# An attention and mixture-of-experts kernel: weight chunks fetched and converted sooner, and the first rows in halves, where the experts open

## Chip, cores and metric

One core of one Trainium2 chip. The metric is the device time of one execution in microseconds; 530.26 us is the median of 3 runs of the kernel before (529.9 to 531.05).

## What is computed

The reference has three stages. A linear attention with the features exp(p) and exp(-p) runs over 4 batches, 8 heads, 576 positions and a head size of 64. A gated block follows: a causal convolution of 5 taps and a sigmoid give a gate, and the output is (gate * (x @ w_val)) @ w_out. Last comes a mixture of 8 experts over 2304 tokens of 512 columns, and this is the stage that the change touches:

```python
logits = np.einsum('bsd,de->bse', x, w_gate)
local_gate = 1.0 / (1.0 + np.exp(-np.einsum('bsd,de->bse', x, w_local).squeeze(-1)))
...
        fresh_e = int(np.argmax(logits[b, s]))
        if s == 0 or local_gate[b, s] < 0.5:
            e = fresh_e
        else:
            e = prev_e if prev_e >= 0 else fresh_e
...
        h = np.maximum(x[b, s] @ w1[e], 0.0)
        out[b, s] = p[e] * (h @ w2[e])
```

w1 is 512 x 1024 and w2 is 1024 x 512 for each expert, all in float32.

## The kernel before

Each engine has its own program, and the programs meet at semaphores. TensorE (PE) multiplies and transposes, ScalarE (ACT) and VectorE (DVE) read the results out of PSUM, GpSimd (POOL) scatters and stores rows through indirect DMAs, and SyncE (SP) issues the loads. In the page, "DVE x <- ACT y" means that DVE waited for ACT.

**Split operands.** Products in this part are made of three passes (`product`, L660 to L664). Each operand is held as a rounded high part and a low rest, and PE adds high by high, high by low and low by high. So every operand is made in two steps: ACT copies it into the high part, and DVE subtracts that from the whole, which gives the low part. For the rows of a tile these are `y_t` at L1151 and L1406, for the hidden layer `h_t` at L1177 and L1437, and for the weights `round_weights` (L1111) and `rest_of_weights` (L1264).

**Weights.** A chunk is 128 x 1024 values, 512 KB. An expert has 8 chunks, 4 of w1 and 4 of w2; chunks 0 to 7 belong to expert 0 and 8 to 15 to expert 1. They land in 12 places, `ring`, of which the first 4 are called `stage` in the trace. SP issues all 64 loads in one loop (L498 to L504), and `place_free` holds each back until its place is free: for chunks 4 to 11 that is when DVE has made the rest (`w_lo`) of the chunk four before. Two sets of row loads stand inside this loop. Ahead of chunk 8 is `load_first_rows` (L483 to L491), which waits until the gated rows are converted (`g_hi`, `g_lo`) and until as many scattered tiles have `arrived` as the first 128 rows of expert 0 need. Ahead of chunk 12 are `load_second_rows` and `load_few` (L463 to L470, L493 to L496), which wait until all 18 tiles have `arrived`.

**Before the experts.** PE multiplies 18 tiles of gated rows by w_out. ACT copies each result to `ytok` (L1125), and POOL scatters it to `sorted_rows` in HBM, ordered by expert (L592). POOL counts a scatter as arrived (`all_arrived`, L583) when its DMA is complete.

**A tile of an expert.** PE transposes 128 rows (`turn_y`, L875), multiplies them by w1 in two halves of 512 columns (`up`), transposes each half of the hidden layer (`turn_h`, L881) and multiplies by w2 (`down`). ACT applies the Relu (L1169), copies the transposes (L1177) and reads the rows of the next tile (`read_y`, L1146 to L1154: first the two meta columns, position and gate, then the 512 columns). After `read_y` of tile 1 and later it issues the load of the rows after that (L1143). DVE makes the low parts, copies the meta columns (`meta_cur`, L1440), makes the low part of the next rows (L1441) and scales the output (`o_sb`, L1450), which POOL stores (L612). The next `read_y` waits for `meta_cur`. Expert 0 has two tiles here, 0 and 1, and 18 tiles run in all. Up to 32 rows of an expert beyond whole tiles, the few rows, go through products of their own (L898 to L933).

**The opening.** After the last product with w_out, PE transposes the first rows (`turn_y(0)`, L994) and then makes 12 products of constants (`keep_going`, L769, L995; each float32 product shows as two matmuls in the trace). ACT reads the first rows with `read_y(0)` (L1156), DVE makes their low part (L1455), and expert 0 begins (L935).

**Conversions in tile 0.** The first tile of expert 0 is marked by `begins`. In it ACT converts five chunks of expert 1 (8 to 12) at its end, after `read_y(1)`, after a wait for all `arrived` tiles and after the two copies of the transposed few rows (L1179 to L1188). DVE makes their rests after the output of tile 0 (L1451 to L1452). The other three chunks, 13 to 15, follow after the tiles of expert 0 (L367).

Of the kernel before, what the change touches and what calls it, by code (L numbers as in the profile page):

```python
# [5 lines left out]
P = 128  # L6
F32 = mybir.dt.float32
F32R = mybir.dt.float32r
I32 = mybir.dt.int32
ALU = mybir.AluOpType  # L10
# [31 lines left out]
def attention_moe_kernel(nc, kq, v_aug, w_phi, w_val, conv_w, w_out, w_out_t, w_gl, w1, w2, out):  # L42
    B, S, C = out.shape
# [4 lines left out]
    CT = C // P  # L48
# [167 lines left out]
    with ctx:  # L216
# [7 lines left out]
        def sem(name):  # L224
            return ctx.enter_context(nc.semaphore(name))
# [59 lines left out]
        ht_ok = sem("ht_ok")  # L285
        o_ok = sem("o_ok")
        o_read = sem("o_read")
        meta_ok = sem("meta_ok")
        out_done = sem("out_done")
        o_free = sem("o_free")  # L290
# [22 lines left out]
        assert 4 + PADS <= PAIRS  # L313

        lg_pieces = [(kv_ps, slice(0, 512)), (num_ps[:, 0, :], slice(512, LGS))]
        lgt_ps = [num_ps[:, 1, :], proj_ps[0]]

        def last_pairs():
# [86 lines left out]
        def _(sp):  # L405
# [90 lines left out]
                sp.dma_start(ysl[:], sorted_rows[P:2 * P, :]).then_inc(slot_in, 16)  # L496

            for i in range(2 * CPU * E):  # L498
                if i == 2 * CPU:
                    load_first_rows()  # L500
                if i == 2 * CPU + STAGES:
                    load_second_rows()
                    load_few()
                load_chunk(i)  # L504
# [116 lines left out]
        def _(pe):  # L621
# [147 lines left out]
            def keep_going(count, x, w):  # L769

                for _ in range(count):
                    nc.tensor.matmul(kv_ps[:, 0:P], x[:], w[:], start=True, stop=True)
# [95 lines left out]
                    turn_logits()  # L868


            h_ps = [num_ps[:, 0, :], num_ps[:, 1, :]]
            th_ps = [proj_ps[0], proj_ps[1]]
            ty_ps, o_ps = turn_ps[0], turn_ps[1]

            def turn_y(t):  # L875
                pe.wait_ge(slot_in, t * 16 + 16)
                for c in range(CT):
                    ins = nc.tensor.transpose(ty_ps[:, c * P:(c + 1) * P], ysl[:, c * P:(c + 1) * P], ident[:])  # L878
                ins.then_inc(ty_ok, 1)
# [55 lines left out]
            def begin(e, t, fresh, few, _):  # L935

                up_w = wts[2 * e % UNITS]
                if few:
                    few_up(e)
                pe.wait_ge(yt_ok, t + 1)  # L940
                for c in range(CT):
                    up(e, up_w, fresh, 0, c)
                if few:
                    few_turn(e)
                up(e, up_w, fresh, 1, 0)
                up(e, up_w, fresh, 1, 1)
                if few:
                    few_down(e)

            def up(e, up_w, fresh, half, c):  # L950
                if fresh and half == 0:
                    pe.wait_ge(w_lo, 2 * CPU * e + c + 1)
                cols = slice(c * F + half * 512, c * F + (half + 1) * 512)
                ins = product(h_ps[half], [y_t[:, i, c, :] for i in range(2)], [up_w[:, i, cols] for i in range(2)],
                              c == 0, c == CT - 1)
                if c == CT - 1:
                    ins.then_inc(h_ok, 1)
# [33 lines left out]
                    turn_few()  # L991

            pe.wait_ge(y_read, TT - 1)
            turn_y(0)  # L994
            keep_going(12, ones, lower)  # L995
            def leave_out(e):
                if e >= 2:
                    pe.wait_ge(few_pe, 3 * (e - 1))
# [6 lines left out]
        def _(act):  # L1005
# [103 lines left out]
            def round_weights(i):  # L1109
                landed(act, i)  # L1110
                nc.scalar.copy(weight_chunk(i)[0], ring[ring_slot(i)]).then_inc(w_hi, 1)  # L1111
# [34 lines left out]
            def read_y(t):  # L1146
                act.wait_ge(ty_ok, t + 1)
                if not isinstance(t, int) or t >= 1:
                    act.wait_ge(meta_ok, t)
                nc.scalar.copy(meta_next[:], ysl[:, C:ROW]).then_inc(yt_copy, 1)  # L1150
                nc.scalar.copy(y_t[:, 0].rearrange("p c x -> p (c x)"), turn_ps[0][:]).then_inc(y_hi, 1)  # L1151
                if not isinstance(t, int) or t >= 1:
                    act.wait_ge(yt_copy, t + 1)
                    load_slots(t + 1)  # L1154

            read_y(0)  # L1156

            def tile_of(e, t, fresh, few, chunks):
                if few:
                    act.wait_ge(few_pe, of_few(e, FEW_UP))  # L1160
                    nc.scalar.activation(few_h[:], kv_ps[:, 0:F // GRP], ACT.Relu).then_inc(few_act, 1)
                if fresh and e >= 1:
                    act.wait_ge(o_ok, t)
                begins = fresh and e == 0
                for i in [] if begins else chunks[0:1]:
                    round_weights(i)
                for half in range(2):
                    act.wait_ge(h_ok, t * 2 + half + 1)
                    nc.scalar.activation(h_sb[:, half * 512:(half + 1) * 512], num_ps[:, half, :], ACT.Relu).then_inc(h_read, 1)  # L1169
                    if half == 0 and few:  # L1170
                        act.wait_ge(few_pe, of_few(e, FEW_TURNED))
                        nc.scalar.copy(few_ht[:], mix_ps[:, 0:F // GRP]).then_inc(few_act, 1)
                    if half == 0 and not begins:
                        for i in chunks[1:2]:
                            round_weights(i)
                    act.wait_ge(th_ok, t * 2 + half + 1)
                    nc.scalar.copy(h_t[:, 0, half * 4:(half + 1) * 4, :].rearrange("p k x -> p (k x)"),  # L1177
                                   proj_ps[half][:]).then_inc(h_hi, 1)
                read_y(t + 1)  # L1179
                if begins:  # L1180
                    act.wait_ge(arrived, TT)
                    for s, bank in enumerate([kv_ps, mix_ps]):
                        act.wait_ge(few_turned, s + 1)
                        nc.scalar.copy(few_y[:, s, :, :].rearrange("p c x -> p (c x)"), bank[:]).then_inc(few_y_ok, 1)
                    for i in chunks[0:2]:
                        round_weights(i)
                for i in chunks[2:5]:
                    round_weights(i)  # L1188

            def leave_out(e):  # L1190
# [8 lines left out]
        def _(dve):  # L1199
# [202 lines left out]
                    rest_of_weights(t - POOL_LO)  # L1402

            def rest_of_y(t):
                dve.wait_ge(y_hi, t + 1)
                V.tensor_tensor(y_t[:, 1].rearrange("p c x -> p (c x)"), turn_ps[0][:],  # L1406
                                y_t[:, 0].rearrange("p c x -> p (c x)").bitcast(F32), ALU.subtract).then_inc(yt_ok, 1)

            def prepare_few():

                spare = absmax[:, 0:E]
                dve.wait_ge(few_meta_in, 16 * GRP)
                V.tensor_copy(spare, few_meta[:, :, 0].bitcast(I32)).then_inc(few_prep, 1)
                dve.wait_ge(few_prep, 1)
                V.tensor_scalar(spare, spare, float(GRP), group[:, 0:1], ALU.mult, ALU.add).then_inc(few_prep, 1)
                dve.wait_ge(few_prep, 2)
                V.tensor_copy(few_to[:], spare).then_inc(few_prep, 1)
                V.memset(few_o[:], 0.0).then_inc(few_prep, 1)
                dve.wait_ge(few_prep, 4)
# [7 lines left out]
            def tile_of(e, t, fresh, few, chunks):  # L1427
                begins = fresh and e == 0
                for i in [] if begins else chunks[0:1]:
                    rest_of_weights(i)  # L1430
                for half in range(2):
                    if half == 1 and not begins:
                        for i in chunks[1:2]:
                            rest_of_weights(i)
                    dve.wait_ge(h_hi, t * 2 + half + 1)
                    parts = [h_t[:, i, half * 4:(half + 1) * 4, :].rearrange("p k x -> p (k x)") for i in range(2)]
                    V.tensor_tensor(parts[1], proj_ps[half][:], parts[0].bitcast(F32), ALU.subtract).then_inc(ht_ok, 1)  # L1437
                dve.wait_ge(yt_copy, t + 1)
                dve.wait_ge(o_free, t + 1)
                V.tensor_copy(meta_cur[:], meta_next[:]).then_inc(meta_ok, 1)  # L1440
                rest_of_y(t + 1)  # L1441
                if begins:
                    prepare_few()
                if few:
                    scale_few(e)
                for i in [] if begins else chunks[2:5]:
                    rest_of_weights(i)
                dve.wait_ge(meta_ok, t + 1)
                dve.wait_ge(o_ok, t + 1)
                V.tensor_scalar(o_sb[:], turn_ps[1][:], meta_cur[:, 1:2], None, ALU.mult).then_inc(o_read, 1)  # L1450
                for i in chunks[0:5] if begins else []:  # L1451
                    rest_of_weights(i)  # L1452

            dve.sem_inc(o_read, 1)
            rest_of_y(0)  # L1455
            def leave_out(e):
                if e >= 2:
                    dve.wait_ge(few_o_ok, e - 1)
# [59 lines left out]
```

## Time and profile before

| | before |
|---|---|
| median of 3 runs | 530.26 us (529.9 to 531.05) |
| profiled execution, span | 528.5 us |
| profiled execution, own time beside the span | not given by the page |
| PE busy | 509.0 us, 96% of the span |
| DVE, ACT, POOL busy | 304.2, 262.1, 220.2 us |
| DMA | 75.34 MB, 143 GB/s on average |

The span runs from the first to the last instruction of one profiled execution; a run's time is that of an execution without the profiler's view. Busy times are averages over stages with different limits, so the table says which engine is occupied, and only the rows further down say what each wait costs. All times in rows are counted from the start of the span. A matmul row's duration includes its way through the array, so that the distance between two starts, and not the duration, is what one costs. In this kernel SP's loads run on the queue that the profile calls q1, ACT's on q10 and POOL's on q0.

### The profile page before, as it was taken

The numbers are of one execution on the slowest core, as the hardware profiler recorded it, in microseconds if no ns is written. First come the engines' busy times: TensorE is split into PE (matmuls) and PEld (weight loads), VectorE is DVE, ScalarE is ACT, GpSimd is POOL, SyncE is SP. The second block draws the span as 40 slices with busy tenths as digits, with TensorE's granted clock in tenths as the row PEclk, the third lists the DMA queues.
The fourth block names the chain that finished last, engine by engine and source line by source line (L and its number), as shares of the span: only waits on it lengthen the run. The fifth ranks groups of instructions, "written<-read, shape, count | busy, mean of one in ns | idle before, by whom it ended". The sixth has DMA issues, their size and how long they took to land. (4 is left out here: it accounts for less than half of the span.)

```text
span 528.5 us, 13344 instructions
## 1 busy us (share of the span) xinstructions
PE 509.0 (96%) x5386; PEld 431.4 (82%) x5386; DVE 304.2 (58%) x492; ACT 262.1 (50%) x450; POOL 220.2 (42%) x224
## 2 busy tenths in 40 slices
PE   6998999999999999999998999999999999999993
PEld 5897999999999998678886777888887777888872
DVE  5686878889887654386515657522375568522231
ACT  3565676676785331553625556322555557422330
POOL 3079999999999950437610011001101102100001
PEclk9999999999999999999999999999999999999998
DMA  8465474655500000007579398211382876111101
GB/s 290 143 226 189 138 233 149 211 182 151 190 32 1 1 1 0 1 1 241 219 249 340 107 338 317 89 40 40 101 296 53 346 287 257 41 40 41 54 24 44
DMA packets 31351, 75.34 MB, mean 143 GB/s; under 512 B 4159, under 2 KB 4415, under 8 KB 31296
## 3 DMA queue, kind: packets, MB, share of 16 engines
q1 hardware_dynamic: 25600, 60.37, 33.9%
q0 software_dynamic: 3104, 9.46, 4.6%
q10 hardware_dynamic: 2592, 4.74, 3.1%
q8 instruction: 39, 0.64, 0.5%
q14 instruction: 16, 0.13, 0.1%
HBM read 57.46 MB, written 17.55 MB: 142 GB/s over the span
## 5 line engine op out<-in xcount | busy, mean ns | idle before, releaser
L568 POOL TENSOR_TENSOR gate<-gate,tap 128x576 f32<-128x576 f32 x64 | 93.2, 1456 | 5.3
L612 POOL DMA_INDIRECT out_rows<-o_sb,meta_cur x18 | 18.6, 1034 | 151.9 <-DVE o_sb L1450 151.9
L1437 DVE TENSOR_TENSOR h_t<-pair_ps,h_t 128x512 fp32r<-128x512 f32 x36 | 24.9, 690 | 88.4 <-ACT h_t L1177 88.4
L662 PE MATMUL turn<-wts,h_t 128*128 128x512 f32 x144 | 60.0, 417 | 0.7 <-issue 0.7
L662 PE MATMUL num_ps<-wts,y_t 128*128 128x512 f32 x144 | 59.5, 413 | 1.1 <-PEq L999 1.1
L663 PE MATMUL turn<-wts,h_t 128*128 128x512 f32 x144 | 57.0, 396 | 0.0
L663 PE MATMUL num_ps<-wts,y_t 128*128 128x512 f32 x144 | 56.9, 395 | 0.0
L664 PE MATMUL turn<-wts,h_t 128*128 128x512 f32 x144 | 56.8, 395 | 0.0
L664 PE MATMUL num_ps<-wts,y_t 128*128 128x512 f32 x144 | 56.8, 395 | 0.0
L1211 DVE TENSOR_REDUCE absmax<-pair_ps 128x8 f32<-128x1024 f32 x31 | 38.0, 1225 | 28.9 <-PE pair_ps L671 28.8
L1169 ACT ACTIVATE h_sb<-num_ps 128x512 f32<-128x512 f32 x36 | 21.6, 599 | 65.7 <-PE num_ps L664 65.7
L564 POOL TENSOR_SCALAR tap<-x_t,conv_sb 128x576 f32<-128x576 f32 x64 | 52.7, 823 | 0.0
L1012 ACT ACTIVATE q_phi<-turn 128x512 f32<-128x512 f32 (+1 forms) x96 | 40.3, 497 | 14.4 <-PE turn L637 13.2
L1264 DVE TENSOR_TENSOR wts<-ring,wts 128x1024 fp32r<-128x1024 f32 x36 | 42.4, 1218 | 1.0 <-ACT wts L1111 1.0
L710 PE MATMUL kv_ps<-v_sb,k_phi 128*64 128x65 f32 (+1 forms) x1152 | 40.7, 228 | 1.7 <-issue 1.7
L1177 ACT CAST h_t<-pair_ps 128x512 fp32r<-128x512 f32 x36 | 21.1, 587 | 42.3 <-PE pair_ps L885 42.3
L710 PEld LDWEIGHTS kv_ps<-v_sb,k_phi 128*64 128x64 f32 x1152 | 38.4, 137 | 4.4 <-issue 4.4
L1220 DVE TENSOR_TENSOR shifted<-pair_ps,absmax 128x1024 f32<-128x1024 f32 x31 | 37.9, 1224 | 2.5
L1039 ACT ACTIVATE k_phi<-shifted 128x1152 f32<-128x1152 f32 x32 | 35.5, 1157 | 7.8 <-DVE shifted L1220 7.4
L1264 DVE TENSOR_TENSOR wts<-stage,wts 128x1024 fp32r<-128x1024 f32 x28 | 33.4, 1218 | 10.1 <-issue 6.7
L606 POOL DMA_INDIRECT out_rows<-few_o,few_to x7 | 8.4, 1194 | 73.3 <-DVE few_o L1425 50.2
L662 PE MATMUL pair_ps<-xs,wval_hi 128*128 128x288 f32 x128 | 37.8, 296 | 0.0
(212 smaller groups left out, 1119.6 us busy)
## 6 DMA issues: line engine op xcount, KB each, us to landing
ring<-in_w SPq DMA_DIRECT2D x36, 512.0 KB, 7.1
stage<-in_w SPq DMA_DIRECT2D x28, 512.0 KB
kq_t<-in_kq SPq DMA_DIRECT2D x15, 576.0 KB, 6.2
sorted_rows<-padrow SPq DMA_DIRECT2D x9, 771.0 KB, 5.7
v_sb<-in_v_aug SPq DMA_DIRECT2D x16, 325.0 KB, 3.3
ysl<-sorted_rows ACTq DMA_DIRECT2D x18, 257.0 KB
wout_t<-in_w_out_t SPq DMA_DIRECT2D x1, 1024.0 KB, 8.7
wval_sb<-in_w_val SPq DMA_DIRECT2D x1, 1024.0 KB, 10.1
```

What stands on the lines that cost most here:

```text
L564: nc.gpsimd.tensor_scalar(into, src, conv_sb[:, c, t:t + 1], 0.0, ALU.mult, ALU.add).then_inc(conv_step, 1)
L568: nc.gpsimd.tensor_tensor(g, g, tap[:, t % 2, :], ALU.add).then_inc(conv_step, 1)
L662: nc.tensor.matmul(dst, x[0], w[0], start=first, stop=False)
L663: nc.tensor.matmul(dst, x[0], w[1], start=False, stop=False)
L664: return nc.tensor.matmul(dst, x[1], w[0], start=False, stop=last)
L710: ins = nc.tensor.matmul(kv_ps[a * HALF:(a + 1) * HALF, f * 2 * KVW + cols.start:f * 2 * KVW + cols.stop], k_phi[:, at, f * FEAT + a * HAL ...
L1012: ins = nc.scalar.activation(q_phi[:, f, at:at + w, :].rearrange("p s x -> p (s x)"), turn_ps[min(j, 1)][:, 0:w * P], ACT.Exp, scale=sign)
L1039: nc.scalar.activation(k_phi[:, at:at + G, f * FEAT:(f + 1) * FEAT], shifted[:, at:at + G, :], ACT.Exp, scale=sign).then_inc(k_phi_ok, 1)
L1211: nc.vector.tensor_reduce(absmax[:, at], src, AX.X, ALU.max, apply_absolute_value=True).then_inc(maxed, 1)
L1220: nc.vector.tensor_tensor(shifted[:, at, :], src, absmax[:, at].unsqueeze(2).to_broadcast([P, w, FEAT]), ALU.subtract).then_inc(shifted_ok, 1)
L1264: nc.vector.tensor_tensor(lo, whole, hi.bitcast(F32), ALU.subtract).then_inc(signal, 1)
L1437: V.tensor_tensor(parts[1], proj_ps[half][:], parts[0].bitcast(F32), ALU.subtract).then_inc(ht_ok, 1)
```

## The change

- SP issues chunks 8 to 11 ahead of the first rows. First rows, second rows and few rows then stand together ahead of chunk 12.
- The first rows are transposed into two PSUM banks, two column blocks each. ACT and DVE make high and low part of each half in turn, and the two meta columns are copied behind them. PE begins expert 0 when the first half is ready and waits for the second half before the third column block.
- 5 products of constants are made instead of 12.
- In tile 0, ACT waits for all `arrived` tiles and converts chunks 8, 9 and 10 before it reads the rows of tile 1; chunks 11 and 12 stay behind the few rows. DVE makes the rests of chunks 8 and 9 before it copies `meta_cur`, that of chunk 10 before it scales the output, and those of 11 and 12 after it.

```diff
@@ -313,6 +315,7 @@
         lg_pieces = [(kv_ps, slice(0, 512)), (num_ps[:, 0, :], slice(512, LGS))]
+        first_y_ps = [turn_ps[0], mix_ps]
         lgt_ps = [num_ps[:, 1, :], proj_ps[0]]
...
@@ -496,9 +499,8 @@
             for i in range(2 * CPU * E):
-                if i == 2 * CPU:
+                if i == 2 * CPU + STAGES:
                     load_first_rows()
-                if i == 2 * CPU + STAGES:
                     load_second_rows()
                     load_few()
                 load_chunk(i)
...
@@ -868,6 +870,14 @@
+            def turn_first_y():
+                pe.wait_ge(slot_in, 16)
+                for c in range(CT):
+                    bank = first_y_ps[2 * c // CT]
+                    at = c % (CT // 2) * P
+                    ins = nc.tensor.transpose(bank[:, at:at + P], ysl[:, c * P:(c + 1) * P], ident[:])
+                ins.then_inc(ty_ok, 1)
+
...
@@ -937,8 +947,10 @@
-                pe.wait_ge(yt_ok, t + 1)
+                pe.wait_ge(y0_ok if fresh and e == 0 else yt_ok, t + 1)
                 for c in range(CT):
+                    if fresh and e == 0 and c == CT // 2:
+                        pe.wait_ge(yt_ok, 1)
                     up(e, up_w, fresh, 0, c)
...
@@ -991,8 +1003,8 @@
             pe.wait_ge(y_read, TT - 1)
-            turn_y(0)
-            keep_going(12, ones, lower)
+            turn_first_y()
+            keep_going(5, ones, lower)
...
@@ -1153,7 +1165,16 @@
-            read_y(0)
+            def read_first_y():
+
+                act.wait_ge(ty_ok, 1)
+                for half in range(2):
+                    cs = slice(half * CT // 2, (half + 1) * CT // 2)
+                    nc.scalar.copy(y_t[:, 0, cs].rearrange("p c x -> p (c x)"),
+                                   first_y_ps[half][:, 0:CT // 2 * P]).then_inc(y0_hi, 1)
+                nc.scalar.copy(meta_next[:], ysl[:, C:ROW]).then_inc(yt_copy, 1)
+
+            read_first_y()
...
@@ -1176,15 +1197,16 @@
+                if begins:
+                    act.wait_ge(arrived, TT)
+                    for i in chunks[0:3]:
+                        round_weights(i)
                 read_y(t + 1)
                 if begins:
-                    act.wait_ge(arrived, TT)
                     for s, bank in enumerate([kv_ps, mix_ps]):
                         act.wait_ge(few_turned, s + 1)
                         nc.scalar.copy(few_y[:, s, :, :].rearrange("p c x -> p (c x)"), bank[:]).then_inc(few_y_ok, 1)
-                    for i in chunks[0:2]:
-                        round_weights(i)
-                for i in chunks[2:5]:
+                for i in chunks[3:5] if begins else chunks[2:5]:
                     round_weights(i)
...
@@ -1402,7 +1424,7 @@
             def rest_of_y(t):
-                dve.wait_ge(y_hi, t + 1)
+                dve.wait_ge(y_hi, t)
...
@@ -1435,12 +1457,15 @@
+                for i in chunks[0:2] if begins else []:
+                    rest_of_weights(i)
                 dve.wait_ge(yt_copy, t + 1)
                 dve.wait_ge(o_free, t + 1)
                 V.tensor_copy(meta_cur[:], meta_next[:]).then_inc(meta_ok, 1)
                 rest_of_y(t + 1)
                 if begins:
                     prepare_few()
+                    rest_of_weights(chunks[2])
...
@@ -1448,11 +1473,20 @@
                 V.tensor_scalar(o_sb[:], turn_ps[1][:], meta_cur[:, 1:2], None, ALU.mult).then_inc(o_read, 1)
-                for i in chunks[0:5] if begins else []:
+                for i in chunks[3:5] if begins else []:
                     rest_of_weights(i)
 
+            def rest_of_first_y():
+
+                for half in range(2):
+                    dve.wait_ge(y0_hi, half + 1)
+                    cs = slice(half * CT // 2, (half + 1) * CT // 2)
+                    V.tensor_tensor(y_t[:, 1, cs].rearrange("p c x -> p (c x)"), first_y_ps[half][:, 0:CT // 2 * P],
+                                    y_t[:, 0, cs].rearrange("p c x -> p (c x)").bitcast(F32),
+                                    ALU.subtract).then_inc(yt_ok if half else y0_ok, 1)
+
             dve.sem_inc(o_read, 1)
-            rest_of_y(0)
+            rest_of_first_y()
```

## Rows read from the trace of the kernel before

**Rows 1.** The page's first line.

```profile
span 528.5 us, 13344 instructions
```

**Rows 2.** Waits of PE, 255 to 345 us (us in total, times, longest us).

```profile
PE pair_ps L885 <- ACT h_sb L1169: 1.8, 1, 1.8
```

**Rows 3.** Stretches (us, then busy us of PE to POOL, PEclk, DMA share, GB/s).

```profile
345.00:520.00 175.00, 173.86 (x1065) 138.43 (x1063) 77.34 (x102) 75.17 (x119) 18.89 (x18) 1.00 0.36 124
289.00:291.00 2.00, 0.19 (x2) 0.11 (x2) 2.00 (x2) 1.84 (x3) 0.00 (x0) 1.00 0.96 356
```

**Rows 4.** Timeline of the opening (start us, us, engine, line, what; [idle before]).

```profile
267.93 0.60 PE L878 MATMUL turn<-ident,ysl 128*128 128x128 f32 x4
...
268.36 2.84 PE L772 MATMUL kv_ps<-lower,ones 128*128 128x128 f32 x24
268.61 0.20 ACT L1150 COPY meta_next<-ysl 128x2 f32<-128x2 f32 x1
268.70 0.59 ACT L1151 CAST y_t<-turn 128x512 fp32r<-128x512 f32 x1
269.32 0.69 DVE L1406 TENSOR_TENSOR y_t<-turn,y_t 128x512 fp32r<-128x512 f32 x1 [6.15 <-ACT y_t L1151]
...
270.96 0.48 PE L662 MATMUL num_ps<-wts,y_t 128*128 128x512 f32 x1
```

**Rows 5.** Timeline of the stall in tile 1 of expert 0.

```profile
284.64 0.48 PE L662 MATMUL num_ps<-wts,y_t 128*128 128x512 f32 x1
...
285.50 3.90 ACT L1111 CAST wts<-stage 128x1024 fp32r<-128x1024 f32 x4
...
288.69 0.40 PE L664 MATMUL num_ps<-wts,y_t 128*128 128x512 f32 x1
...
290.24 0.61 ACT L1169 ACTIVATE h_sb<-num_ps 128x512 f32<-128x512 f32 x1
...
290.90 0.66 PE L885 MATMUL pair_ps<-ident,h_sb 128*128 128x128 f32 x4 [1.81 <-ACT h_sb L1169]
```

**Rows 6.** Line L1161: duration ns min/median/max, first and last start us.

```profile
L1161 ACT ACTIVATE few_h<-kv_ps x4: 373/384/385, 301.4 to 505.1; 128x256 f32<-128x256 f32 x4
```

**Rows 7.** Timeline of ACT at the end of tile 0, and of DVE's rests.

```profile
278.70 0.59 ACT L1177 CAST h_t<-pair_ps 128x512 fp32r<-128x512 f32 x1 [0.82 <-PE pair_ps L885]
...
282.64 0.19 ACT L1150 COPY meta_next<-ysl 128x2 f32<-128x2 f32 x1 [3.35 <-PE turn L878]
...
286.59 4.63 DVE L1264 TENSOR_TENSOR wts<-stage,wts 128x1024 fp32r<-128x1024 f32 x4 [1.08 <-ACT wts L1111]
```

**Rows 8.** Timeline of SP: its DMA issues.

```profile
264.13 0.34 SPq L491 DMA_DIRECT2D ysl<-sorted_rows  x1
...
275.97 0.33 SPq L496 DMA_DIRECT2D ysl<-sorted_rows  x1
...
278.88 6.37 SPq L461 DMA_DIRECT2D ring<-in_w  x8
```

**Rows 9.** Timeline of DVE before the opening.

```profile
261.34 1.23 DVE L1264 TENSOR_TENSOR wts<-stage,wts 128x1024 fp32r<-128x1024 f32 x1 [0.42 <-ACT wts L1111]
262.49 0.68 DVE L1264 TENSOR_TENSOR gs<-gate,gs 128x512 fp32r<-128x512 f32 x1
```

**Rows 10.** Stretches of one microsecond around the first rows' load.

```profile
264.00:265.00 1.00, 1.00 (x6) 0.82 (x5) 0.00 (x0) 0.00 (x0) 0.91 (x1) 1.00 0.00 0
...
269.00:270.00 1.00, 1.00 (x11) 1.00 (x11) 0.68 (x1) 0.29 (x1) 0.45 (x1) 1.00 1.01 385
```

**Rows 11.** Timeline of POOL: the last scatter.

```profile
269.55 0.96 POOL L592 DMA_INDIRECT sorted_rows<-ytok,pos_i  x1 [1.84 <-ACT ytok L1125]
```

**Rows 12.** Timeline: ACT's load of tile 2's rows, and their use.

```profile
282.86 0.40 ACTq L1143 DMA_DIRECT2D ysl<-sorted_rows  x1
...
292.79 0.60 PE L878 MATMUL turn<-ident,ysl 128*128 128x128 f32 x4
```

**Rows 13.** DMA queues, 290 to 291 us (packets, MB, share of 16 engines).

```profile
q10 hardware_dynamic: 4, 0.01, 1.6%
```

More of the change, by code:

```diff
@@ L287, in attention_moe_kernel @@
         o_read = sem("o_read")
+        y0_hi = sem("y0_hi")
+        y0_ok = sem("y0_ok")
         meta_ok = sem("meta_ok")
```

## The prediction

> **What bounds the kernel now.** The sum below is made against the span on the page [rows 1]. I read the waits of TensorE (PE) next, from 255 to 345 us, where the experts open: the long one is 1.8 us, before the transposes of L885, released by ScalarE's (ACT's) `h_sb` [rows 2]. Then the stretches: from 345 to 520 us PE is busy for 173.86 of 175.00 us [rows 3], so a microsecond that PE saves near 270 us should arrive at the end as a microsecond.
>
> The timeline of the opening shows a second loss, which no wait reports because PE is kept busy in it [rows 4]. The first rows are transposed from 267.93. ACT copies the two meta columns (268.61) and then the whole `y_t` (268.70 to 269.29); VectorE (DVE) ends the low part at 270.01. The first product of expert 0 starts only at 270.96, because 24 constant matmuls, begun at 268.36, fill 2.84 us (0.118 us each). So 0.95 us is filler after the operands were ready, and the 1.65 us before that hide the chain of copies.
>
> The timeline of the stall [rows 5] shows why ACT is late: tile 1 of expert 0 begins at 284.64, ACT converts five weight chunks from 285.50, and only then, at 290.24, does the Relu that PE waits for. Eighteen products start from 284.64 to 288.69, 0.24 us apart; one such step later, at 288.93, the transposes could start. They start at 290.90: a loss of 1.97 us.
>
> **The change, part by part, on PE's path.**
>
> *First rows in halves, five constant products.* Five calls instead of twelve remove 14 of the 24 matmuls: the filler ends at 268.36 + 10 x 0.118 = 269.54. The chain: the first half is copied where the meta copy stood, at 268.61. A 128x256 ACT operation out of PSUM takes 0.38 us [rows 6], against 0.59 for 128x512, so it ends at 268.99. The half subtraction on DVE is not in the trace. It lies between half of the 0.69 of a 128x512 one and all of it, 0.35 to 0.69; I take ACT's proportion, 0.38/0.59 of it, 0.45. ACT's end to DVE's start is 0.03 (269.29 to 269.32); for DVE's end to PE I allow twice that. So PE may start at 268.99 + 0.03 + 0.45 + 0.06 = 269.53, just as the filler ends: 269.55. Gain 270.96 - 269.55 = **1.41 us**; bounds 1.19 (DVE half 0.69, start 269.77) and 1.42 (the filler then ends last). The second half costs an ACT and a DVE instruction more; they run while PE works on the first six products (6 x 0.24 = 1.4 us, to 270.9), and its operand is ready near 269.9; without that cover, what lies beyond 270.9 would be PE's. The halves lie in two PSUM banks, so ACT reads one while DVE reads the other. The meta copy moves behind both; DVE needs it some 10 us later.
>
> *Three conversions sooner.* ACT ends its `h_t` copy of tile 0 at 279.29 and then has nothing until 282.64, when the transposes of the next rows are there [rows 7]. Three conversions at 0.95 us (four take 3.90, overlapping by 0.1) fit: shifted by the 1.41 of the opening they run from 277.8 to 280.75, and the next rows' transposes come at 281.2. On DVE the rests of chunks 8 and 9 (four take 4.63) now stand ahead of the copy of `meta_cur`. They run from 278.9 to 281.25, so `meta_cur` is written at 281.4, and ACT's read of the next rows, which waits for it, starts 0.15 us later than it could. Meta copy and `y_t` on ACT, 0.7, and the rest on DVE, 0.7, then end at 282.85; PE wants tile 1 at 284.64 - 1.41 = 283.23. That is a cover of 0.4 us, the thinnest in this account: each tenth beyond it is a tenth on PE. The rest of chunk 10 stands ahead of `o_sb`, which is ready at about 285.3; the store of GpSimd (POOL) and PE's next down products (289.7) wait for it, and have the time.
>
> Two conversions, chunks 11 and 12, stay behind the few-rows copies: 285.50 - 1.41 = 284.1 to 286.0. The Relu's input is ready at 283.23 + 12 x 0.24 + 0.15 = 286.25, so it ends near 286.85, and PE comes to its transposes at 288.93 - 1.41 = 287.5. The wait goes whole: **1.97 us**, bounds 0.3 (chunk 12, the first of the ring issued at 278.88, lands as late as 287, and conversion, Relu and handover then end at 289.2) and 1.97. What is late next on PE is then nothing in the waits listed.
>
> ACT's wait for all `arrived` rows moves ahead of the conversions and of the read of the next rows, which queue behind it. In the trace that count is complete by 275.97, when SyncE (SP), which waits for it too, issues the second rows [rows 8]; ACT comes to it at 277.85. Cost nothing, with 1.9 us to spare.
>
> *Chunks 8 to 11 ahead of the first rows.* The same 4 issues of about 0.5 us each move past SP's waits for the gated rows, and SP stops instead for the rests of chunks 4 to 7, of which the last ends at 262.57 [rows 9]; first and second rows queue behind that. SP's release for the first rows, a DVE subtraction, ends only at 263.17, so these still go at about 264.13. The conversions do not need the early fetch: the trace has these chunks issued right after the first rows, and ACT's first conversion comes at 277.8. So this part is worth nothing by itself; bounds -1.1 (first rows late, below) and 0. It empties the queues later: from 265 on they run full in the trace [rows 10], and the last scatter, issued at 269.55 [rows 11], shares them with these four chunks. The first rows, of the same size, took at most 3.8 us from issue to PE's use; at that pace the count would be complete near 273.4, and second rows, few rows and chunks 12 to 18 follow it, up to 2.5 us sooner. PE waits for none of them now.
>
> One rule of the Trainium skill speaks against this part: "DMA: Bandwidth & Descriptors", section "Queues, rings and completion order", says that a DMA engine takes the descriptors of one queue in the order of their ring. By it the first rows stand behind all of chunk 11, and it is a mechanism for the first rival. No row of this trace shows it: the first rows had nothing ahead of them in SP's queue.
>
> **Sum.** 1.41 + 1.97 = 3.38. Against the span of 528.5 that gives 525.1. The page gives no own time for the profiled execution beside its span; the median of the three runs shown, 530.26, stands 1.76 above it, and I leave that difference as it is: 530.26 - 3.4 = **526.9 us**. A measurement can tell about 0.2% of this kernel, 1.06 us, from no change; the three runs lie from 529.9 to 531.05.
>
> **Rivals.**
> 1. *First rows land late.* PE transposes them at 267.93 without a wait, 3.8 us after the issue, and nothing covers a delay. Chunk 11 is 128 rows of 4 KB, 512 KB; at 385 GB/s [rows 10] it is 1.4 us of the queues. Issued at 262.65, with 0.9 us or more from issue to first bytes (issue at 264.13, share 0.00 until 265), it is out by 265, when the rows' own bytes begin: no loss. If chunk 10 lags too, the rows come up to 1.4 later, at worst all of it on PE; I price 1.1: 2.3 gained, 528.0 us. Chance 0.08.
> 2. *Rows of tile 2 late.* ACT's own load for them, issued at 282.86, is used by PE at 292.79 [rows 12], and packets of ACT's queue still run after 290 [rows 13], beside ring chunks issued from 278.88. After the change PE wants these rows at 289.4. If the chunks do not move sooner, the load ends no sooner than now, PE waits up to 1.5 us, and 1.9 are left: 528.4 us. For it: the load is visibly slowed. Against it: if the arrival is sooner, less weight is queued ahead of it. Chance 0.12. The Trainium skill, "DMA: Bandwidth & Descriptors", section "Queues, rings and completion order", also says that a DMA engine alternates between queues packet by packet. By that, as an estimate, 0.26 MB at half of 385 GB/s would be in within 2.5 us, by 285.4, and this rival could not be; the trace disagrees.
> 3. *Slower than before.* ACT now stops at the arrival count before it converts and before it reads the next rows. Place: 277.85 us. Price: every microsecond that the count is late, beyond the 0.4 of cover, is one of PE's. It decides from 277.85 + 0.4 + 3.4 = 281.7, that is if scatters beside chunks 8 to 11 come in 5.7 us later than now; at 7 us late the time is 531.6. For it: scatters and these chunks now share the engines from 255 to 265. Against it: the last scatter sets the count, and it loses that company. Chance 0.03.
> 4. *It does not do what it says.* "Ahead" is 1.9 us for the last of the four chunks, since they wait for rests; and ACT's two remaining conversions can still be the last thing before the Relu, if chunk 12 lands late. With half of the stall left: 527.9; with all of it: 528.9. Chance 0.07.
>
> PE's granted clock is no rival: it is 1.00 in the stretch in which PE works 0.19 of 2.00 us [rows 3], and I expect no longer gap.
>
> **How the numbers follow.** The forecast has 0.70, at 526.9. The range takes rivals 1 and 2 and half of 4 in at the top, 528.5, and goes at the bottom 0.8 below the sum, which is the spread of the runs about their median: 526.1. Faster by over 0.2% is under 529.2: the forecast with rivals 1, 2 and 4 has 0.97; I move 0.05 of it to causes that I have not listed and that would take most of the gain: 0.92 faster, 0.05 same, 0.03 slower.
>
> **What would show each step.** Right: the first product of L662 on `num_ps` near 269.5, with ten constant matmuls before it; three conversions on ACT before the next rows' meta copy; no wait of PE for `h_sb` near 287; the low part of tile 1's `y_t` done before 283.2; second rows issued before 275. Wrong: a wait of PE at L878, for the first rows (rival 1) or for those of tile 2 (rival 2); ACT idle before its first early conversion (rival 3); the Relu of tile 1 still right behind a conversion, with PE idle (rival 4). A gain under 1.8 us or over 4 would mean that this account of two losses is wrong, above all that what PE saves here does not reach the end.

## The result, and the profile after

The changed kernel's median is 528.13 us (526.9 to 529.79, 15 runs) beside 530.89 us for the kernel before in the same comparison (529.59 to 533.06, 15 runs). The ratio is 0.9949, with a 95% interval from 0.9936 to 0.9961: 2.7 us faster by the ratio, where 526.9 us and 3.4 us were forecast. A second comparison, told below, gave 0.9979 (0.9959 to 0.9999); the experiments show in part why the gain is not steady.

The span of the changed kernel's profiled execution on its page, against [rows 1]:

```profile
span 525.7 us, 13303 instructions
```

The waits of PE from 255 to 345 us in the changed kernel, in the columns of [rows 2]:

```profile
PE num_ps L665 <- issue: 1.1, 1, 1.1
PE turn L878 <- DMA ysl<-sorted_rows: 0.8, 1, 0.8
```

The 1.8 us for the Relu is gone. A wait of 0.8 us for the load of the first rows is there in its place. (The 1.1 us lies where an expert begins; before has one of 1.1 us there too.)

The timeline of the changed kernel's opening, which answers to [rows 4]:

```profile
267.39 0.40 PE L666 MATMUL turn<-wout_hi,gs 128*128 128x512 f32 x1
268.61 0.41 PE L878 MATMUL turn<-ident,ysl 128*128 128x128 f32 x2 [0.82 <-DMA ysl<-sorted_rows]
268.86 0.38 PE L878 MATMUL mix_ps<-ident,ysl 128*128 128x128 f32 x2
269.08 1.28 PE L774 MATMUL kv_ps<-lower,ones 128*128 128x128 f32 x10
270.16 0.50 PE L664 MATMUL num_ps<-wts,y_t 128*128 128x512 f32 x1
...
269.28 0.37 ACT L1173 CAST y_t<-turn 128x256 fp32r<-128x256 f32 x1 [0.86 <-PE mix_ps L878]
...
269.68 0.42 DVE L1484 TENSOR_TENSOR y_t<-turn,y_t 128x256 fp32r<-128x256 f32 x1 [6.81 <-ACT y_t L1173]
270.02 0.41 DVE L1484 TENSOR_TENSOR y_t<-mix_ps,y_t 128x256 fp32r<-128x256 f32 x1
```

The last product with w_out starts at 267.39, and the transposes could follow 0.23 us later. They start 1.22 later, 0.98 us late. From the transposes on all is as forecast: ACT's half takes 0.37, DVE's 0.42, and the ten constants end where the first half is ready. The first product starts 2.77 us after the last one with w_out; in the kernel before it is 3.27 (267.69 to 270.96).

The timeline around tile 1 in the changed kernel, which answers to [rows 5, 7]:

```profile
278.41 2.94 ACT L1123 CAST wts<-stage 128x1024 fp32r<-128x1024 f32 x3
282.02 0.19 ACT L1162 COPY meta_next<-ysl 128x2 f32<-128x2 f32 x1 [0.67 <-DVE meta_cur L1464]
...
285.61 1.06 ACT L1123 CAST wts<-ring 128x1024 fp32r<-128x1024 f32 x1
286.94 0.60 ACT L1190 ACTIVATE h_sb<-num_ps 128x512 f32<-128x512 f32 x1 [0.28 <-PE num_ps L666]
...
282.73 0.69 DVE L1428 TENSOR_TENSOR y_t<-turn,y_t 128x512 fp32r<-128x512 f32 x1 [0.80 <-ACT y_t L1163]
...
283.86 0.48 PE L664 MATMUL num_ps<-wts,y_t 128*128 128x512 f32 x1
...
288.14 0.60 PE L895 MATMUL pair_ps<-ident,h_sb 128*128 128x128 f32 x4
```

The three conversions fit before the next rows. The low part of tile 1's rows is ready at 283.42, 0.44 us before PE wants it at 283.86. ACT now waits 0.28 for PE before the Relu, and the transposes come at 288.14, one step after the last product.

SP's issues in the changed kernel, which answer to [rows 8]:

```profile
254.47 8.16 SPq L464 DMA_DIRECT2D stage<-in_w  x4
263.85 0.33 SPq L494 DMA_DIRECT2D ysl<-sorted_rows  x1
272.49 0.33 SPq L499 DMA_DIRECT2D ysl<-sorted_rows  x1
...
275.40 9.06 SPq L464 DMA_DIRECT2D ring<-in_w  x8
```

The first rows go out 0.3 us sooner than before by the clock of the span, and so does everything else there, as the stretches before 260 were 0.3 shorter in this execution. All rows have arrived by 272.49, 3.5 us sooner than in [rows 8].

**Where the time went.** Executions differ by tenths, and sometimes by 2 to 3 us, before the experts open. Three of the profiles (e1, e8, e11) reach the last product with w_out 2.2 to 2.5 us later than that of before. Near 45 us, in the first stage, PE waits 2.0 to 2.2 us in them, and then the clock granted to TensorE is at half for 3.2 us and more; the other profiles wait 0.8 to 1.7 us there and keep the full clock. This is the stretch after that wait in e8 (us, busy us of PE to POOL, granted clock, DMA share, GB/s):

```profile
45.30:48.50 3.20, 3.20 (x59) 3.18 (x55) 0.14 (x1) 0.00 (x0) 3.12 (x3) 0.50 0.03 8
```

The change has no part in that stage. So I measure from the start of the last product with w_out in three parts: A to the first product of expert 0, B from there to the first few-rows product of expert 1, C to the start of the last product of all. Each number is a difference of two starts in PE's timeline of that run's trace. In the kernel before A begins, and B ends, with these:

```profile
267.69 0.40 PE L664 MATMUL turn<-wout_hi,gs 128*128 128x512 f32 x1
...
299.35 1.93 PE L909 MATMUL kv_ps<-stage,few_y 128*32 128x256 f32 x32
```

In the changed kernel B ends with this:

```profile
296.54 1.93 PE L919 MATMUL kv_ps<-stage,few_y 128*32 128x256 f32 x32
```

| run | A | B | C | sum |
|---|---|---|---|---|
| before | 3.27 | 28.39 | 220.23 | 251.89 |
| the change | 2.77 | 26.38 | 220.28 | 249.43 |
| the change again (e12) | 4.92 | 26.80 | 220.26 | 251.98 |
| rows first (e1, e11) | 1.80, 1.81 | 26.41, 26.38 | 220.39, 220.59 | 248.60, 248.78 |
| two ahead (e2, e10) | 1.81, 1.81 | 26.37, 26.37 | 220.25, 220.25 | 248.43, 248.43 |
| three ahead (e8) | 1.81 | 26.40 | 220.67 | 248.88 |
| fetch only (e3) | 4.08 | 28.40 | 220.27 | 252.75 |
| opening only (e4) | 1.81 | 29.98 | 220.27 | 252.06 |
| conversions only (e5) | 3.27 | 26.38 | 220.22 | 249.87 |
| no filler (e6) | 2.23 | 26.37 | 220.24 | 248.84 |
| whole rows (e7) | 2.29 | 26.40 | 220.25 | 248.94 |
| rows on ACT's queue (e9) | 2.68 | 26.39 | 220.24 | 249.31 |

The change takes 0.50 from A and 2.01 from B. The forecast had 1.41 and 1.97. C differs by 0.05 between the two, so what PE saves here reaches the end. The sums differ by 2.46 us; the spans of the two profiles differ by 2.8, and 0.30 of that lies ahead of the last product with w_out, where PE's program is the same in both.

### The profile page after: what moved, and what is told of

It is laid out like the page before. It is cut to its first block and busy times, and to the rows that moved or that the text cites. A ratio compares the mean times of both kernels' runs of the same rounds, so it can differ in the third digit from the quotient of the medians.

```text
span 525.7 us, 13303 instructions
## 1 busy us (share of the span) xinstructions
PE 507.9 (97%) x5372; PEld 430.0 (82%) x5372; DVE 304.4 (58%) x493; ACT 262.2 (50%) x451; POOL 220.4 (42%) x224
```

## The experiments

Each ratio is to the kernel before, run in the same comparison, and each time is a median. The quoted paragraph is what was expected before the run.

Theory A: the first rows come late because chunks 8 to 11 are fetched ahead of them and fill the DMA engines. Theory B: they are late for another reason, the scatters.

**e1, rows first.** The change, with the first rows ahead of chunk 8 again.

```diff
+                if i == 2 * CPU + 0:
+                    load_first_rows()
                 if i == 2 * CPU + STAGES:
-                    load_first_rows()
                     load_second_rows()
                     load_few()
```

> The change, but the first rows are again issued ahead of chunk 8, the chunks behind them. Theory A (the first rows come late because chunks 8 to 11 stand ahead of them and share the engines): no wait at the first rows' transposes, first product of expert 0 about 0.9 us sooner than in the changed kernel, and the whole 3.4 us under the kernel before (ratio 0.9936), unless rival 2 takes some back. Theory B (the rows are late for another reason, the scatters): the wait of 0.8 us stays, 2.7 under before (0.9949). Rival 2 (rows of tile 2 late, once the chunks go later): a wait of PE at the transposes near 290 of up to 1.5 us, and only 1.9 to 2.7 under before.

Ratio 0.9936 (0.9924 to 0.9949), 527.19 us. PE's timeline at its opening:

```profile
270.15 0.40 PE L667 MATMUL turn<-wout_hi,gs 128*128 128x512 f32 x1
270.38 0.38 PE L879 MATMUL turn<-ident,ysl 128*128 128x128 f32 x2
...
271.95 0.50 PE L665 MATMUL num_ps<-wts,y_t 128*128 128x512 f32 x1
```

The transposes follow after 0.23 us, without a wait, and A is 1.80: theory A. (Loads and products are both 2.5 us later in this profile; from issue, at 266.60, to transposes it is 3.8 us, as in the kernel before.) All rows arrive late again (SP issues the second rows at 278.38, 8.2 us after 270.15; in the change it is 5.1), and there is no wait at the rows of tile 2: rival 2 falls, and the sooner arrival is worth nothing.

**e2, two ahead.** The same edit with `2 * CPU + 2`: chunks 8 and 9 ahead, 10 and 11 behind.

> The change, but only chunks 8 and 9 ahead of the first rows, 10 and 11 right behind them. Theory A, with chunks 10 and 11 (in at 267 and 267.8 in the changed kernel) as the ones in the way: rows in time, first product 0.9 us sooner, 3.4 us under before, and no wait for the rows of tile 2, as half of the weight is out of the way. If any fetch ahead delays the rows: a wait of 0.3 to 0.8 us stays and 2.6 to 3.1 are gained. Theory B: 2.7, as the change.

Ratio 0.9957 (0.994 to 0.9973), 527.89 us from 6 runs. The trace gives A = 1.81 and the smallest sum in the table. The runs spread from 526.3 to 529.39, so the ratio alone doesn't tell it from the change.

**e3, fetch only.** The kernel before with only the change in SP's loop.

> The kernel before with one part of the change: chunks 8 to 11 ahead of the first rows. Theory A: PE waits about 0.9 us for the first rows, the 12 constant products follow in full, and the kernel is slower than before by 0.9 us (ratio 1.0017). Theory B: no new wait, within 0.1% of before. In both, all rows have arrived about 3 us sooner than before, and no wait of PE goes with that.

Ratio 1.0027 (1.0008 to 1.0046), 531.83 us: this part by itself makes the kernel slower. PE's timeline shows the place:

```profile
267.11 0.40 PE L663 MATMUL turn<-wout_hi,gs 128*128 128x512 f32 x1
268.12 0.63 PE L877 MATMUL turn<-ident,ysl 128*128 128x128 f32 x4 [0.62 <-ACT ytok L1124]
268.59 2.84 PE L771 MATMUL kv_ps<-lower,ones 128*128 128x128 f32 x24
271.19 0.48 PE L661 MATMUL num_ps<-wts,y_t 128*128 128x512 f32 x1
```

The transposes are 0.78 us late, and A is 4.08, 0.81 more than before. The trace puts this wait down to ACT's `ytok`, but that copy runs only after the product at 267.11 and does not hold these transposes in any run with timely rows. The load itself was issued at 263.56 and landed 4.4 us later, at 268.0, just before the transposes: it is the same wait as the changed kernel's.

**e4, opening only.** The kernel before with halves and 5 constants.

> The kernel before with one part of the change: first rows in halves and 5 constant products; fetch order and tile 0 as before. By the account of the prediction 1.4 us under before (ratio 0.9974), first product of expert 0 near 269.5, and the wait of 1.8 us for the Relu of tile 1 unchanged. A rival: the chain of halves is no shorter than the filler was, and the gain is 0.5, as in the changed kernel.

Ratio 0.9974 (0.9961 to 0.9987), 529.53 us: 1.4 us, as expected. A is 1.81, a gain of 1.46. But B is 1.59 longer than before, and the timeline and the stretch show something that I had ruled out:

```profile
288.65 1.01 PE L896 MATMUL pair_ps<-ident,h_sb 128*128 128x128 f32 x4 [1.80 <-ACT h_sb L1191]
289.32 0.78 PE L665 MATMUL num_ps<-wts,y_t 128*128 128x512 f32 x1
289.89 0.63 PE L666 MATMUL num_ps<-wts,y_t 128*128 128x512 f32 x1
290.32 0.63 PE L667 MATMUL num_ps<-wts,y_t 128*128 128x512 f32 x1
```

```profile
288.65:292.10 3.45, 3.45 (x11) 2.76 (x12) 2.16 (x3) 0.59 (x1) 0.00 (x0) 0.52 0.88 360
```

After the wait of 1.80 us, the granted clock is 0.52 for 3.45 us, the 1.2 GHz level with an edge, and products start 0.43 apart instead of 0.23. After the same wait of 1.8 in the kernel before the clock stayed at 1.00, and so it did in e3. The stretch in [rows 3] ends with that wait; this one follows it in the kernel before:

```profile
290.90:294.30 3.40, 3.40 (x22) 2.91 (x22) 2.06 (x3) 1.19 (x2) 0.00 (x0) 1.00 0.60 242
```

**e5, conversions only.** The kernel before with the conversions and rests of tile 0 moved as in the change.

> The kernel before with one part of the change: three conversions ahead of the read of tile 1's rows, and the rests moved with them; fetch order and opening as before. By the account of the prediction the wait for the Relu of tile 1 goes, 2.0 us under before (ratio 0.9963). From the opening-only run, where the wait of 1.8 us was followed by 3.4 us at a granted clock of 0.50 and 1.6 us more: if that happens in part of the runs of before too, the median gain is more, 2.0 to 2.8. A rival: conversions that early hold back the rows of tile 1, and PE waits before tile 1, so that under 1.5 is gained.

Ratio 0.9958 (0.9942 to 0.9973), 528.42 us, 2.2 us. B falls by 2.01, A stays. The three conversions end at 281.97, the read of tile 1's rows starts at 282.63, and PE does not wait. Opening (1.46) and stall (2.01) are separate and add up: 3.47, which is what the two-ahead runs show (251.89 - 248.43 = 3.46).

**e6, no filler.** Two ahead, and the line `keep_going(5, ones, lower)` taken out.

> Two chunks ahead of the first rows as in the second run, and no constant products at all. Theory: with 5 of them the filler ends where the chain of the first half ends (both at 269.0 in that run), so leaving them out changes the start of the first product by under 0.1 us: same time as with 5 (3.0 to 3.5 us under before). Rival: without them PE is idle for 1.1 us and its granted clock falls, as after the 1.8 us wait of the opening-only run; then the first products are 0.43 apart and some 1.6 us are lost.

Ratio 0.9923 (0.9902 to 0.9944), 527.17 us from 4 runs. PE waits 1.08 us and the clock stays at 1.00:

```profile
270.43 0.47 PE L665 MATMUL num_ps<-wts,y_t 128*128 128x512 f32 x1 [1.08 <-DVE y_t L1484]
```

From transposes to first product it is 1.70 us, against 1.58 in e2, so the constants cost nothing here, and one profile without them shows no lower clock. A is 2.23, 0.42 more than in e2: 0.30 of it because in this execution the transposes were late, with two chunks ahead, and 0.12 from there to the first product.

**e7, whole rows.** Two ahead, 5 constants, but one bank, one copy and one subtraction for the first rows.

```diff
-                for half in range(2):
-                    cs = slice(half * CT // 2, (half + 1) * CT // 2)
-                    nc.scalar.copy(y_t[:, 0, cs]...
+                nc.scalar.copy(y_t[:, 0].rearrange("p c x -> p (c x)"), turn_ps[0][:]).then_inc(y0_hi, 1)
```

> Two chunks ahead as in the second run, 5 constant products, but the first rows whole: one bank, one copy of 0.59 on ACT, one subtraction of 0.69 on DVE. If the halves earn what the chain says, the first product comes 0.47 us later (0.59 + 0.69 against 0.38 + 0.43), 2.28 instead of 1.81 after the last product with w_out, and 2.9 to 3.0 of the gain is left. Rival: the halves earn nothing, as their second operations hold the first products up; then no difference in that distance.

Ratio 0.9951 (0.9932 to 0.997), 528.4 us. A is 2.29: the halves are worth 0.48 of the opening's 1.46, as reckoned, and the shorter filler the other 0.98.

**e8, three ahead.** `2 * CPU + 3` in SP's loop.

> The change with chunks 8, 9 and 10 ahead of the first rows and 11 right behind them. Theory A by size: with all four ahead the rows are 0.98 us late, with two none; chunk 11 alone is 1.3 us of the queues, so with three the rows are 0 to 0.3 late and 3.1 to 3.4 are gained. Rival: what delays them is the whole traffic from 255 on, chunk 10 as much as 11: 0.4 to 0.9 late, 2.5 to 3.0 gained.

Ratio 0.9949 (0.9931 to 0.9966), 528.64 us from 6 runs: by the ratio 2.7 us under before, 0.4 less than the 3.1 at least that theory A expected, with an interval that takes both theories in. In its profile the rows are in time (A = 1.81) and C is 0.44 longer, for which I have no cause. How the lateness grows with the number of chunks isn't settled: 0, 0, 0 and 0.3 late in the four profiles with two (e2, e7, e10, e6), 0 in one with three.

**e9, rows on ACT's queue.** The change with all four ahead, but ACT issues the first rows. `load_first_rows` moves from SP's program into ACT's.

```diff
...
+                if t == TT - 3:
+                    load_first_rows()
```

> The change with all four chunks ahead, but the first rows loaded from ACT's queue instead of SP's, at the same time (near 264 us, between ACT's copies for the sixteenth and seventeenth tile; the place allows only inputs that need 10 arrived tiles or fewer, as these do). Ring theory: the rows are late because they stand behind chunks 10 and 11 in SP's own queue; from another queue they are in by 267 and PE does not wait, last product with w_out to first product 1.8 instead of 2.77, 3.4 us under before (ratio 0.9936). Sharing theory: the 16 engines are full from 263 to 267 whatever the queue, and the load is late by 0.5 to 1.5 us as in the changed kernel, or more, as ACT's load of tile 2's rows was; ratio 0.994 to 0.997.

Ratio 0.999 (0.9971 to 1.001), 530.03 us. ACT issues at the same time, and PE's transposes are as late as in the change:

```profile
263.80 0.40 ACTq L1124 DMA_DIRECT2D ysl<-sorted_rows  x1
```

```profile
267.46 0.40 PE L655 MATMUL turn<-wout_hi,gs 128*128 128x512 f32 x1
268.59 0.41 PE L867 MATMUL turn<-ident,ysl 128*128 128x128 f32 x2 [0.74 <-ACT ytok L1134]
```

The ring theory does not explain the lateness: the rows are 0.90 late out of a queue in which nothing stands ahead of them. What is left is the traffic of the other queues, as the sharing theory has it. The packets of ACT's queue (q10) show that the load also begins late. It has none until 266; from 266 to 267 it has these (packets, MB, share of 16 engines), 89 of its 144:

```profile
q10 hardware_dynamic: 89, 0.17, 46.9%
```

That is 2.2 us after the issue. In the kernel before, SP's queue moves its first packets 0.9 to 1.2 us after the issue at 264.13 (none until 265 [rows 10], 21 by 265.3). In what way the other transfers hold back the start of a load whose own queue is empty, no run here shows. The Trainium skill, "DMA: Bandwidth & Descriptors", section "Issuing engines are not separate DMA queues", says that DMAs of SP, ACT and GpSimd run on the same 16 engines and interleave, whoever issues them. This run agrees in so far as the load comes no sooner for being issued by ACT. The median is 0.6 us above the changed kernel's in the same comparison (e12, 529.44), and the ratio misses the 0.994 to 0.997 that was expected. The runs also reach 533.42 us: that one has a mean granted clock of 0.989, where the profiled run, 527.44 us, has 0.996.

**e10, e11, e12: three orders on one chip.** Two ahead and rows first once more, beside the changed kernel itself.

> Two chunks ahead of the first rows, once more, beside the changed kernel. If the rows' lateness is what the change loses, this is about 0.9 us under the changed kernel, 3.4 under before (0.9936), less by some tenths in executions in which the rows are a little late (0.3 us in one profile so far).

> First rows ahead of all four chunks, once more, beside the changed kernel. Rows in time in every execution, so 0.8 to 1.0 us under the changed kernel and 3.4 under before (0.9936), if the later arrival of all rows (278 instead of 272) still costs PE nothing.

> The changed kernel itself, beside the three above on one chip: 2.5 to 2.8 us under before (0.9947 to 0.9953), the first rows 0.7 to 1.0 us late.

Two ahead 527.17 us, 0.994 (0.9916 to 0.9963); rows first 528.56 us, 0.994 (0.9916 to 0.9963); the change 529.44 us, 0.9979 (0.9959 to 0.9999). The change gained less than the 2.5 us that was expected of it, 1.1 by the ratio and 1.5 between the medians. Its second profile shows an execution in which it gains nothing. PE's timeline, then three stretches (us, busy us of PE to POOL, PEclk, DMA share, GB/s):

```profile
267.24 0.40 PE L666 MATMUL turn<-wout_hi,gs 128*128 128x512 f32 x1
269.49 0.46 PE L878 MATMUL turn<-ident,ysl 128*128 128x128 f32 x2 [1.85 <-DMA ysl<-sorted_rows]
269.74 0.63 PE L878 MATMUL mix_ps<-ident,ysl 128*128 128x128 f32 x2
270.17 2.34 PE L774 MATMUL kv_ps<-lower,ones 128*128 128x128 f32 x10
272.16 0.77 PE L664 MATMUL num_ps<-wts,y_t 128*128 128x512 f32 x1
```

```profile
267.00:269.40 2.40, 0.64 (x3) 0.19 (x1) 0.00 (x0) 0.59 (x1) 0.56 (x2) 1.00 0.73 287
269.40:272.90 3.50, 3.41 (x16) 3.34 (x17) 0.76 (x2) 0.74 (x3) 0.66 (x1) 0.55 0.21 80
272.90:276.00 3.10, 3.10 (x15) 2.45 (x14) 0.00 (x0) 0.32 (x1) 0.00 (x0) 0.96 0.58 129
```

The rows are 2.0 us late this time, and after the wait of 1.85 the clock is at 0.55 for 3.5 us: the ten constants take 2.34 instead of 1.28 us. A is 4.92, 2.15 more than in the first profile, and B 0.42 more; the whole sum is that of the kernel before. Of the 2.15 us in A, 1.03 is the later rows, and the rest lies behind the transposes, at half clock.

What filled the engines is seen in the DMA issues: the first rows' load, us from issue to landing, in the change, in its second profile, and in e2 (each a fence of its own):

```profile
ysl<-sorted_rows SPq DMA_DIRECT2D x1, 257.0 KB, 4.6
```

```profile
ysl<-sorted_rows SPq DMA_DIRECT2D x1, 257.0 KB, 5.7
```

```profile
ysl<-sorted_rows SPq DMA_DIRECT2D x1, 257.0 KB, 2.9
```

And the one chunk that the changed kernel issues from 260 to 261 us, chunk 10, then two stretches of the changed kernel, to be held against [rows 10], where the engines idle from 264 to 265:

```profile
stage<-in_w SPq DMA_DIRECT2D x1, 512.0 KB, 6.9
```

```profile
255.00:256.00 1.00, 1.00 (x6) 0.81 (x5) 0.04 (x1) 0.97 (x2) 0.69 (x2) 1.00 0.52 25
...
264.00:265.00 1.00, 1.00 (x6) 0.81 (x5) 0.00 (x0) 0.00 (x0) 0.62 (x1) 1.00 1.07 410
```

Chunk 10 is in flight for 6.9 us, from 260 to 267. So the stretch that was idle when the first rows went out is full. In all four profiles with four chunks ahead, the transposes start 0.1 to 0.2 us after the time at which the load has landed: 263.85 + 4.6 = 268.45 against 268.61 in the change, 268.0 against 268.12 in e3, 268.5 against 268.59 in e9 and 269.4 against 269.49 in e12. So it is this load that PE waits for in each.

Full engines do not account for all of e12. The last packet of SP's queue starts by 268.2 in the change and by 268.4 in e12, and chunk 10 took 5.9 us there, less than 6.9; yet the load counts as landed 0.9 us later than in the change. Why its completion came so late is open. Why chunk 8 begins so slowly, with a share of 0.52 for 25 GB/s, I could not tell.

**Other places for the first rows.** The change with the first rows back ahead of chunk 8, or behind chunk 9, has a sum 0.65 to 1.0 us below the changed kernel's first profile and 3.1 to 3.5 below before. On the one chip where all three ran, both stand at 0.994 against the change's 0.9979. In e1 and e2, on another chip, rows first (0.9936) came out under the 0.9949 that the change had first, and two ahead (0.9957) did not. Between the two of them the runs don't decide.

## Why the prediction was right or wrong

Direction and range were right: 528.13 us lies in 526.1 to 528.5. The forecast itself was 1.2 us too low, of which 0.6 us is the kernel before, whose median came out at 530.89 in the comparison. The rest goes with one step, the chunks ahead of the first rows.

- *Filler and chain*: forecast 1.41, measured 1.46 wherever the rows are in time (e1, e2, e4). The DVE half, taken as 0.45, is 0.42. The ten constants cost 1.08 us from their first start to the first product (269.08 to 270.16), not the 1.18 of the sum, which took the length of the row (2.84) for the distance of starts (2.60). Halves alone earn 0.48 (e7).
- *Stall*: forecast 1.97, measured 2.01 (e5), with the cover of 0.4 us on `y_t` at 0.44.
- *ACT's wait for all rows*: no cost, as said; the count was complete by 272.5, and 273.4 was the estimate. Rival 3 has nothing for it.
- *Chunks ahead of the first rows*, the step that failed: "So this part is worth nothing by itself; bounds -1.1 (first rows late, below) and 0". The value taken was the 0. It costs 0.81 by itself in e3's profile, 0.96 in the change (2.77 against 1.81) and, with the fall of the clock, 3.11 in e12. What failed in it is the reckoning of rival 1, "at 385 GB/s [rows 10] it is 1.4 us of the queues": I let one chunk have the engines to itself and counted when its bytes would pass. Chunk 10 took 6.9 us, with scatters, which already used the engines for part of the time, and two other chunks in flight beside it. Rival 1, given 0.08, is what happened: 0.96 in the first profile, near its price of 1.1. That nothing covers a delay was misread: with the order of before the load lands 2.9 us after its issue (e4; the line of e2 above reads the same), and PE takes the rows after 3.8, so there was 0.9 of cover. In the change it lands after 4.6, 1.7 later, and 0.98 of that shows on PE. That the price came out near is in part luck.
- *Order in the ring*: the order of rings that the prediction gave beside rival 1 does not explain the lateness: e9 has the same one out of another queue.
- *Rival 2*: the rows of tile 2 came in time with the late arrival too (e1), so it fell.
- *PE's clock*: "PE's granted clock is no rival" was wrong, on one row of one trace, and that row covers the wait and not what follows it: in e12 the clock is 1.00 in the stretch with the wait too, and falls only behind it. There a wait that the change itself makes is followed by 3.5 us at half clock; the late rows and the clock together take the whole gain of that execution.

## What to carry to other kernels

A prefetch that only has to be early enough should not be issued just ahead of a small load for which an engine will stand still; the idle time of the DMA engines that the prefetch fills is what made the small load quick. Price such a load by the time from issue to landing of transfers issued in company, and not by bytes over bandwidth. Where executions differ by more than the effect, measure between two landmarks inside the traces.

## What was not expected of the hardware

A wait of PE of 1.8 us can cost nearly twice its length. The granted clock fell to the 1.2 GHz level after a wait of 1.80 us in e4 and of 1.85 us in e12, for 3.4 to 3.5 us, at a cost of 1.6 us in e4 (29.98 against 28.39 in B). After waits of 1.8 us in the kernel before and in e3 it did not fall, and neither after 0.8 in the change or 1.1 in e6. In the first stage it fell after waits of 2.0 to 2.2 us (e1, e8, e11). Where such a fall comes after the wait for the Relu, the change would save more than its 1.97 us, which no trace of the kernel before itself shows; and it opens a new place for the same loss. How often a clock falls can be read in part from the runs without a profile. The five profiles with such a fall have a mean granted clock of 0.991 to 0.993 over the whole execution, the nine others of 0.994 to 0.996. It is 0.993 or lower in 1 of the 15 runs of the change in the first comparison and in 4 of 12 in the second (e12), in 2 of 12 of e3, in 4 of 11 of e9, in none of 6 of e10, and in 4 of 63 of the kernel before. The mean doesn't tell where in the execution the clock fell.
